# Expert layer: probabilities scaled on GpSimd, fp32 value products of two experts side by side, token mixing behind the output projection

### What does this kernel compute?

```python
def _moe_ref(x, w_gate, wq, wk, wv, wo):       # x (4, 576, 512), 4 experts, head width 64
    logits = x @ w_gate
    topk = np.argpartition(-logits, 2, axis=-1)[..., :2]
    w = softmax over the two selected logits, sum + 1e-09
    for e in range(E):
        q, k, v = x @ wq[e], x @ wk[e], x @ wv[e]
        scores = scale * (q @ k.transpose(0, 2, 1))
        scores = np.where(causal, -1000000000.0, scores)
        a = softmax(scores)                     # sum + 1e-09
        ye = a @ v @ wo[e]
        for kk in range(K):
            out += (topk[:, :, kk] == e)[..., None] * w[:, :, kk:kk + 1] * ye

def _moe2_ref(x, U, V, w_ch1, w_ch2):           # U (576, 32), V (32, 576)
    h = x.transpose(0, 2, 1) @ U @ V
    u = x + h.transpose(0, 2, 1)
    return u + np.maximum(u @ w_ch1, 0.0) @ w_ch2
```

### What does the change do?

GpSimd multiplies each tile of probabilities by the gate and by one over the row sum before it is turned; VectorE makes that reciprocal for every tile. The turned probabilities and the values stay in fp32, without parts, and the products of two experts are written to the two halves of the partitions of one bank, which is at once the turned input of the output projection. The turned outputs, their scaling and their turning back go. The token mixing takes the projected rows (which ScalarE has copied out) times U, and its result times V is added to them by VectorE in five further uses for each batch. There are four probability buffers in place of two, the turning lags its scores by two steps instead of one, and the values and gates of a batch are made in the segment of the batch before. Cut to its core:

```diff
         self.wvg = [sb(f"wvg_{n}", [P, DM // P, E * HD + E], F32R) for n in ("hi", "lo")]
         self.wo_s = [sb(f"wo_{n}", [P, E * HD // P, DM], F32R) for n in ("hi", "lo")]
-        self.V_parts = sb("V_parts", [3 * self.RANK, self.SQ], F32R)
-        self.U_sb = sb("U_sb", [P, self.QT, self.RANK])
-        self.V3 = sb("V3", [3 * self.RANK, self.SQ])
+        self.V4 = [sb(f"V4_{n}", [P, self.SQ], F32R) for n in ("hi", "lo")]
...
+    FILL = {(0, 0): [("qk", 1, 0)], (0, 1): [("pv", 1, 0)], (0, 2): [("qk", 1, 1)],
+            (0, 3): [("pv", 1, 1)], (0, 4): [("qk", 2, 0)],
+            (1, 0): [("wo", 0)], (1, 1): [("qk", 2, 1), ("wo", 1)], (1, 2): [("wo", 2)],
+            (1, 3): [("wo", 3), ("wo", 4)], (1, 4): [("qk", 3, 0)],
+            (2, 0): [("down",), ("pv", 0, 0)], (2, 1): [("qk", 3, 1), ("u", 0)],
+            (2, 2): [("u", 1), ("x", 0), ("x", 1)],
+            (2, 3): [("pv", 0, 1), ("x", 2), ("x", 3)], (2, 4): [("x_last",), ("u", 2), ("u", 3)],
+            (3, 0): [("vg", 0), ("vg", 1)], (3, 1): [("vg", 2), ("vg", 3)],
+            (3, 2): [("vg", 4), ("qk", 0, 0)], (3, 3): [("qk", 0, 1), ("u", 4)], (3, 4): []}
+    LAG = 2
+    AT_ONCE = ("down",)
...
+        n = (e * QT + i - LAG) % STEPS
+        uses = FILL[e, i][:1] + [("p", n // QT, n % QT)] + FILL[e, i][1:]
+        return [u for u in uses if not (first and behind(u)) and not (last and ahead(u))]
+    START = [("x", c) for c in range(KC)] + [("x_last",), ("qk", 0, 0), ("qk", 0, 1)] + [
+        ("vg", t) for t in range(QT)]
+    END = [("p", E - 1, QT - 2), ("p", E - 1, QT - 1), ("pv", YC - 1, 0), ("pv", YC - 1, 1)] + [
+        ("wo", t) for t in range(QT)] + [("down",)] + [("u", t) for t in range(QT)]
...
         kT = [sb(f"moe_kT{n}", [P, 2, SQ], F32R) for n in range(2)]
-        probs = [sb(f"moe_probs{n}", [P, SQ]) for n in range(2)]
-        pT = [sb(f"moe_pT_{n}", [P, QT, SQ], F32R) for n in ("hi", "lo")]
+        probs = [sb(f"moe_probs{n}", [P, WIDE]) for n in range(PROBS)]
+        pT = [sb(f"moe_pT{n}", [P, QT, SQ]) for n in range(2)]
         neg_max = sb("moe_neg_max", [P, E, QT])
         row_sum = sb("moe_row_sum", [P, E, QT])
-        oT = sb("moe_oT", [P, SQ])
+        sum_inv = sb("moe_sum_inv", [P, E, QT])
         logits = sb("logits", [P, QT, E])
...
+            def scale(b, e, i):
+                n, rows = step_no(b, e, i), tile_rows[i]
+                p = probs[n % PROBS][0:rows, 0:width(i)]
+                if e + i == 0:
+                    pool.wait_ge(gates_ready, b + 1)
+                pool.wait_ge(inverted, n + 1)
+                nc.gpsimd.tensor_scalar(p, p, sum_inv[0:rows, e, i:i + 1],
+                                        gate[b % 2][0:rows, i, e:e + 1], ALU.mult, ALU.mult
+                                        ).then_inc(scaled, 1)
+            over_segments(scale, lambda b, use: None)
...
+                pe.wait_ge(scaled, n + 1)
                 out = claim(b, ("p", e, i))
+                if n == QT - 1:
+                    pe.wait_ge(zeroed, PADS)
                 if rows < P:
                     settle(pe, pe_passed)
                 for j in range(i + 1):
-                    keys = tile_rows[j]
-                    mm = nc.tensor.transpose(out[0:keys, j * rows:(j + 1) * rows],
-                                             probs[s][0:rows, j * P:j * P + keys],
+                    mm = nc.tensor.transpose(out[:, j * rows:(j + 1) * rows],
+                                             probs[n % PROBS][0:rows, j * P:(j + 1) * P],
...
+            def product(b, pair, half):
+                use, a, z = ("pv", pair, half), half * HALF, (half + 1) * HALF
+                queries = [i for i in range(QT) if i * P < z and (i + 1) * P > a]
+                wait_freed(b, [("p", 2 * pair + m, i) for m in range(2) for i in queries], use)
+                out = claim(b, use)
+                keys = [j for j in range(QT) if j * P < z]
+                for j in keys:
+                    lo = max(a, j * P)
+                    for m in range(2):
+                        mm = nc.tensor.matmul(out[m * HD:(m + 1) * HD, lo - a:HALF],
+                                              vals[b % 2][:, j, 2 * pair + m, :],
+                                              pT[m][:, j, lo:z], start=(j == 0),
+                                              stop=(j == keys[-1]))
                 mm.then_inc(filled, 1)
...
-            def turn_output(b, e):
-                wait_freed(b, [("pv", e, 0), ("pv", e, 1)], ("o", e))
-                out = claim(b, ("o", e))
-                for t in range(QT):
-                    rows = tile_rows[t]
-                    mm = nc.tensor.matmul(out[0:rows, t * HD:(t + 1) * HD], oT[:, span(t)],
-                                          ident2[:, :], start=True, stop=True)
-                mm.then_inc(filled, 1)
...
                         n += 1
-                mm = nc.tensor.matmul(out[0:rows, :], V_parts[:, span(t)], mixed[:, :],
...
+            def mix_down(b):
+                wait_freed(b, [("wo", t) for t in range(QT)], ("down",))
+                out = claim(b, ("down",))
+                for t in range(QT):
+                    rows = slice((t % 2) * 2 * RANK, (t % 2 + 1) * 2 * RANK)
+                    mm = nc.tensor.matmul(out[rows, :], U2[:, t, :], u_out(b)[:, t, :],
+                                          start=(t < 2), stop=(t >= QT - 2))
+                mm.then_inc(filled, 1)
+            def mix_out(b, t):
+                rows, use = tile_rows[t], ("u", t)
+                if t == 0:
+                    wait_freed(b, [("down",)], use)
+                out = claim(b, use)
+                for w in range(2):
+                    mm = nc.tensor.matmul(out[0:rows, :], V4[w][:, span(t)], mixed[:, :],
+                                          start=(w == 0), stop=(w == 1))
                 mm.then_inc(filled, 1)
...
-                                               src[:, 0:HALF], ACT.Copy)
+                    ins = nc.scalar.activation(
+                        pT[e % 2][:, 0:i + 1, span(i)],
+                        src[:, 0:(i + 1) * rows].rearrange("p (j c) -> p j c", c=rows), ACT.Copy)
...
+                elif kind == "pv":
+                    _, pair, half = use
+                    cols = slice(half * HALF, (half + 1) * HALF)
+                    ins = split_lo(nc.vector, yT[1][:, pair, cols], src[:, 0:HALF],
+                                   yT[0][:, pair, cols])
...
+            def invert(n):
+                e, i = n % STEPS // QT, n % QT
+                rows = tile_rows[i]
+                inv = sum_inv[0:rows, e, i:i + 1]
+                dve.wait_ge(exp_done, n + 1)
+                nc.vector.tensor_scalar(inv, row_sum[0:rows, e, i:i + 1], EPS, None, ALU.add
+                                        ).then_inc(eps_added, 1)
+                dve.wait_ge(eps_added, n + 1)
+                nc.vector.reciprocal(inv, inv).then_inc(inverted, 1)
             def maximum(b, e, i):
-                rows = tile_rows[i]
-                n = b * (E * QT) + (e * QT + i + 1)
-                dve.wait_ge(scores_ready, n)
+                n, rows = step_no(b, e, i), tile_rows[i]
+                if n > 0:
+                    invert(n - 1)
+                dve.wait_ge(scores_ready, n + 1)
...
                     lo_of(b, use)
-                elif use[0] == "o":
-                    normalise(b, use[1])
+                elif use[0] == "u":
+                    rows, t = tile_rows[use[1]], use[1]
+                    src, of_bank = staged(b, use)
+                    dve.wait_ge(filled, filled_value(b, use))
+                    nc.vector.tensor_tensor(u_out(b)[0:rows, t, :], src[0:rows, :],
+                                            u_out(b)[0:rows, t, :], ALU.add
+                                            ).then_inc(of_bank, 1)
```

More of the change, by code:

```diff
@@ L622, in load_weights @@
         full = (QT - 1) * P
[L623 to L628, removed]
+        for n in range(2):
+            cols = slice(n * self.RANK, (n + 1) * self.RANK)
+            sp.dma_start(self.U2[:, 0:QT - 1, cols], self.U[0:full, :].rearrange(
+                "(t p) r -> p t r", p=P)).then_inc(loaded, 16)
+            sp.dma_start(self.U2[0:self.SQ - full, QT - 1, cols], self.U[full:, :]
+                         ).then_inc(loaded, 16)
+        for n in range(4):
+            sp.dma_start(self.V4_raw[n * self.RANK:(n + 1) * self.RANK, :], self.V
                          ).then_inc(loaded, 16)
@@ L687, in experts @@
     HALF = SQ // 2
+    WIDE = QT * P
     VG = E * HD + E
+    STEPS = E * QT
+    PROBS = 4
     PARTS3 = ((0, 0), (0, 1), (1, 0))
-    assert H * D == DM and QT == 5 and LAST == 64 and E == 4 and HD == 64
+    assert H * D == DM and QT == 5 and LAST == 64 and E == 4 and HD == 64 and 4 * RANK == P
     tile_rows = [P] * (QT - 1) + [LAST]
-    FILL = {(0, 0): [("pv", 3, 0), ("qk", 1, 0), ("pv", 3, 1)], (0, 1): [("vg", 0)],
[8 rows of a table removed]
```

(217 more changed lines are left out.)

144 lines of the change are left out of this document (51 added, 93 removed), and 8 rows, old and new, of the table FILL.

### What did one profiled run look like?

How to read it: one execution, slowest core, us unless ns; L and a number is a source line. 1 busy time by engine, 2 the same in 40 slices (tenths; PEclk the granted TensorE clock), 3 DMA queues, 4 the chain that set the end, 5 groups by cost and what they waited for, 6 DMA issues and landing times. The chain is left out here.

```text
span 1312.4 us, 20297 instructions
## 1 busy us (share of the span) xinstructions
PE 1245.2 (95%) x7732; PEld 1047.4 (80%) x7732; DVE 719.8 (55%) x1468; ACT 530.6 (40%) x1151; POOL 418.3 (32%) x394
## 2 busy tenths in 40 slices
PE   5999999999999999988899999986999999999998
PEld 4777777777777777777878887776989898989896
DVE  5787877888887778646656666624412121212120
ACT  2555555555555555435656464524301010202020
POOL 6677789996677776410000000001000000000000
PEclk9999999999999999978999899958999999999999
DMA  6111111111111111030000010102310101000000
GB/s 163 56 55 55 51 45 47 52 55 55 55 56 55 55 55 37 10 129 1 1 16 22 9 53 1 37 7 67 116 49 1 48 1 48 0 29 19 25 0 24
DMA packets 46905, 54.46 MB, mean 41 GB/s; under 512 B 10368, under 2 KB 28800, under 8 KB 46304
## 3 DMA queue, kind: packets, MB, share of 16 engines
q1 hardware_dynamic: 46816, 53.27, 12.9%
HBM read 43.82 MB, written 9.44 MB: 41 GB/s over the span
## 5 line engine op out<-in xcount | busy, mean ns | idle before, releaser
L498 DVE TENSOR_REDUCE part_max<-psA 128x1 f32<-128x384 f32 x480 | 249.6, 553 | 90.6 <-PE psA L318 79.5
L459 ACT ACTIVATE pT<-psA 128x576 f32<-128x576 f32 x288 | 187.3, 652 | 185.9 <-PE psA L337 179.2
L318 PE MATMUL psA<-kT,qT 128*128 128x384 f32 x480 | 164.7, 387 | 6.3 <-DVE part_max L498 4.1
L238 POOL TENSOR_TENSOR pT<-pT 128x576 f32<-128x576 f32 x96 | 146.6, 1528 | 29.1 <-ACT pT L459 17.3
L351 PE MATMUL psA<-pT,v_raw 128*64 128x288 f32 x1152 | 153.8, 412 | 0.0
L328 PE MATMUL psA<-qT,kT 128*128 128x288 f32 x576 | 135.8, 317 | 1.5 <-ACT pT L459 0.4
L318 PEld LDWEIGHTS psA<-kT,qT 128*128 128x128 f32 x480 | 83.6, 192 | 52.1 <-DVE part_max L498 27.8
L1578 ACT ACTIVATE hid_hi<-psC 128x384 fp32r<-128x384 f32 x96 | 47.0, 489 | 191.0 <-PE psC L1490 191.0
L1602 DVE SCALAR_TENSOR_TENSOR hid_lo<-psC,hid_hi 128x384 fp32r<-128x384 f32 x96 | 53.4, 557 | 128.4 <-ACT hid_hi L1578 128.4
L337 PE MATMUL psA<-qTm,kT 128*128 128x288 f32 x576 | 123.0, 295 | 0.0
L351 PEld LDWEIGHTS psA<-pT,v_raw 128*64 128x64 f32 x1152 | 77.1, 136 | 52.5 <-issue 6.1
(11 more groups left out here) (173 smaller groups left out, 2207.6 us busy)
## 6 DMA issues: line engine op xcount, KB each, us to landing
k_raw<-in_k SPq DMA_DIRECT2D x32, 288.0 KB, 3.3
v_raw<-in_v SPq DMA_DIRECT2D x32, 288.0 KB, 2.9
q_raw<-in_q SPq DMA_DIRECT2D x32, 256.0 KB, 3.5
w_raw<-in_moe_w_ch SPq DMA_DIRECT2D x1, 4096.0 KB, 14.1
u_rows<-x_all SPq DMA_DIRECT2D x16, 256.0 KB, 2.0
w_raw<-in_moe_w_ch SPq DMA_DIRECT2D x16, 256.0 KB, 2.7
u_first<-u_rows SPq DMA_DIRECT2D x3, 768.0 KB, 4.5
u_second<-u_rows SPq DMA_DIRECT2D x3, 768.0 KB, 4.6
```

The source lines that it names most:

```text
L238: nc.gpsimd.tensor_tensor(pT[:, KT, :], pT[:, KT, :], pT[:, j, :], ALU.add).then_inc(part_summed, 1)
L318: nc.tensor.matmul(maxes[n % 2][:, 0:PIECE], qT[h % 3][:, t * P:(t + 1) * P], kT[u][:, c * PIECE:(c + 1) * PIECE], start=True, stop=True). ...
L459: nc.scalar.activation(pT[:, j, :].rearrange("p (a c) -> p a c", a=2), scores[n % 2][:, :, 0:HALF], ACT.Exp, scale=0.5 * float(D) ** -0.5) ...
L498: nc.vector.tensor_reduce(part_max[u][:, t, c:c + 1], maxes[n % 2][:, 0:PIECE], AX.X, ALU.max).then_inc(max_freed[n % 2], 1)
```

### What were the times without the change?

| what | value |
|---|---|
| time, median of 3 | 1314.55 us (1313.16 to 1314.84) |
| profiled execution: its own time / span | 1314.2 / 1312.4 us |
| TensorE matmul busy | 1245.2 us (95%) |
| VectorE, ScalarE, GpSimd busy | 719.8, 530.6, 418.3 us |
| mean granted TensorE clock | 0.968 of full speed |

### Did it help?

The edit saved 2.4% of the run time.

The changed kernel takes 1282.16 us (median of 4, 1280.62 to 1284.5) against 1314.67 us before (median of 4): ratio 0.976, interval 0.974 to 0.9781, so 32.5 us faster. The forecast was 1280 us.

The account below looks back on a forecast made before the run. TensorE was taken to bound the expert stage, busy 74 of 80 us in a middle batch. About 27 us less net work plus 8 us fewer waits made about 35 us less: 1280 us, 1256 to 1303 in 8 cases of 10.

Parts of the forecast that it names:

- 27 us less work: Expert stage, TensorE: net of all products that leave and come, about 27 us, nearly all on the path.
- The turned outputs, about 20 us, nearly all on the path: Expert stage, TensorE: 16 turned outputs of 1.26 us each leave, about 20 us.
- The value products stay about even: Expert stage, TensorE: 256 fp32 instructions before and after, so about the same time.
- the 0.13 us of the attention: Price per fp32 value instruction, from attention, where two stand side by side and 20 took 2.65 us.
- Mixing about 2 us less: Token mixing on TensorE: old products of about 16 us leave, new ones add about 14 us.
- turning back about 5 us less: Expert stage, TensorE: the turning of the scaled outputs leaves, estimated at about 5 us.
- A lighter VectorE frees 8 us of waits: Expert stage: VectorE a little lighter, two-step lag gives GpSimd time to scale; TensorE waits a further 8 us less.
- the chain that I named as the strongest way to a slower time: Every step: the chain holds TensorE half a microsecond more in 80 steps; with lower clock 40 us, 1320 us; slower 0.09.

### Why was the prediction right, and where its reasons were not?

The time was forecast at 1280 us and is 1282.2 us. The main cause of the 32.5 us: in the expert stage (325.1 us before, 294.3 us after) TensorE has 33 us less work at full clock and loses 12 us less to its lower clock level, and waits 15 us more. Of the 32.5 us, 19.3 us come with the value products in fp32 alone. All the rest of the change, with 35 us less work on TensorE, brings 12 to 13 us more, because 22 us return as waiting.

The forecast had 27 us less work, 8 us less waiting and nothing for the clock; measured are 33 less, 15 more and 12 less. So the time came out right because errors of the terms cancelled, and that is luck. (The forecast also took the stage as 360 us long; it is 325 us, four batches of some 80 us.)

- *The turned outputs, about 20 us, nearly all on the path.* Size right, path wrong. With four fifths of these products left out of the kernel before, TensorE's work fell by 19 us and the time by only 5.9 us. With the same cut on top of fp32 value products, which lighten VectorE, the work fell by 16 us and the time by 4.6 us. They filled the wait for the next expert's queries and keys. This is the step of the forecast that failed most: an amount of TensorE work was read as time at the end because TensorE was busy 74 of 80 us.
- *The value products stay about even.* Mis-sized. From each instruction's start to the next one's (at most to its own end), summed over the stage, they took 40.4 us before and 28.5 us after, 0.158 and 0.111 us each. I had priced both with the 0.13 us of the attention, where every one has 288 columns; here they have 200 on average, and side by side the shorter ones are cheaper. With the same products full width the changed kernel took 1303.6 us instead of 1282.2 us, so two thirds of the gain, 21.4 us, hang on their standing side by side.
- *Mixing about 2 us less, turning back about 5 us less.* Both mis-sized. By the same sums the mixing fell from 29.1 to 21.3 us (what left took 24.2 us, forecast 16; what came took 16.4 us more than the old products with V, forecast 14), and the turning of x and of the scaled outputs from 18.4 to 8.5 us. Part of the difference to the forecast is clock: of the old mixing, the products with wo ran at the lower level in all four batches, at about 630 ns each for 512 columns, where the projection's took 393 ns. These sums hold the clock's share. Turned outputs 21.4, value products 11.9, mixing 7.8 and turning 9.9 make 51 us less; the other products took some 6 us more, and TensorE's busy time fell by 45 us (291.7 to 246.3), of which 33 us are work at full clock.
- *A lighter VectorE frees 8 us of waits.* Right for the value products alone, wrong for the whole change. The kernel before with nothing but its value products put into fp32, hence without low parts of the probabilities, took 1294.6 us instead of 1313.9 us, at unchanged TensorE work, by 8 us less waiting and 14 us less loss to the clock. But the whole change gives the waiting back, and more: 48.0 us where it was 33.4 us. The gates now stand on VectorE and ScalarE just ahead of the parts of the next batch's queries and keys, TensorE waits 13 us at three borders and runs at 1.2 GHz behind each. With the gates made only once the changed kernel took 1270.5 us. Without reciprocals and scaling it took 1271.5 us, so the chain that I named as the strongest way to a slower time, from exponential over reciprocal to the next maximum with GpSimd behind it, is real, but worth 11 us and not 40, and more than half of that in the last batch. These two savings were not tried together.
- *The clock was not in the sum at all*, though the row of the last batch, at 0.79, was in front of me. It is 12 us of the 31 us of the stage, 8.5 us of them in that last batch.

What stays open: what share the lag of two steps has (a lag of one was not tried), and which of the things that fp32 value products change at once (less VectorE work, fewer handings over, another form of product) keeps the clock up. The new mixing and the scaling ahead of the turning were not tried alone, so the 12 to 13 us of the rest are not split among them.

### What carries over to other kernels?

Busy time of the bottleneck engine is not time at the end: look at what follows the work you remove, and if that is waiting for another engine's chain, the saved time turns into waiting, and the clock may take more. Price a part by taking it out alone, in the kernel before, before adding its microseconds up; here one term of 17 us (four fifths of the turned outputs) was worth 6, and one that changed no work (fp32 value products) was worth 19. Where engines go through a common list in order, put a long chain of small operations (here 13 operations of the gates, 3 us) where the work behind it has slack, not ahead of what opens the next stage.

### What did the runs show of the hardware?

Clock and waits can move together, but need not. Taking the gates off the borders saved 8.3 us of waits and another 9.5 us of slow clock. The whole change, however, brought 15 us more waiting and 12 us less loss to the clock, and leaving out most turning products on top of fp32 value products brought 10 us more waiting at the same loss (21.4 and 20.9 us). The Trainium skill, page "TensorE: Matmul & The Clock Gate", section "HAM oscillation — how this bites in real kernels", tells of a matmul engine that is throttled again after idle gaps. The border gaps of 3.8 to 5.2 us agree, each with a stretch at 1.2 GHz behind it. In the kernel before, however, the clock also fell where TensorE had stood for no more than 1.2 us at a time in the 10 us ahead, while the thin products of the mixing (32 columns) ran:

```profile
735.00:740.00 5.00, 4.23 (x35) 3.68 (x34) 3.27 (x15) 1.02 (x4) 0.00 (x0) 1.00 0.00 0
740.50:747.00 6.50, 6.50 (x24) 4.96 (x23) 2.69 (x10) 2.97 (x11) 0.00 (x0) 0.50 0.00 0
```

TensorE is busy all through the second window and still at half clock. In two other batches it fell just behind these products, for about half as long. No run here isolates what made it fall there.

Two fp32 products whose results go to the two halves of a bank's partitions run at the same time: with 288 columns the instruction takes 406 ns in either form, but the next one starts after 121 ns side by side and after 242 ns full width (medians at full clock).
